# Attention with a decaying state: another order of the same instructions on four engines and in the transfer queue, and the state's update in two column halves of the array

## The chip, the core and the metric

The kernel runs on one core of a Trainium2 chip. The metric is the device time of one execution in microseconds (us), from the first to the last instruction and what lies around it. The core has TensorE (matrix products and weight loads), VectorE, ScalarE, GpSimd, and SyncE, whose queue issues the transfers between memory and the core here. Each engine works through its own instructions in their order. They wait for one another by semaphores alone.

## What is computed

Four batches, 8 heads, 768 tokens, 48 numbers per head. The first stage is an attention with a complex state that decays at every token; two feed-forward stages follow, which the change does not touch.

```python
def _attn_ref(q, k, v, a_re, a_im):
    mag = np.sqrt(a_re * a_re + a_im * a_im)
    scale = np.minimum(mag, 0.999) / (mag + 1e-06)
    a_re_n, a_im_n = (a_re * scale, a_im * scale)
    for t in range(S):
        ar, ai = (a_re_n[:, :, t, :, None], a_im_n[:, :, t, :, None])
        new_re = ar * S_re - ai * S_im
        new_im = ar * S_im + ai * S_re
        kv = np.einsum('bhd,bhe->bhde', k[:, :, t], v[:, :, t])
        S_re, S_im = (new_re + kv, new_im)
        y[:, :, t] = np.einsum('bhd,bhde->bhe', q[:, :, t], S_re)
    return y

def reference(**kwargs):
    attn_out = _attn_ref(**attn_kwargs)
    x = attn_out.transpose(0, 2, 1, 3).reshape(B * S, H * D)
    x = _moe_ref(x=x, **moe_kwargs)       # each token through one of 8 experts
    return _moe2_ref(x=x, **moe2_kwargs)  # h = max of three products, h @ w_out
```

## The kernel before

**Tiles and pairs.** Attention cuts the tokens into 24 tiles of 128 (6 chunks of 4 batches; tile n is chunk n // 4 of batch n % 4). Two neighbouring tiles, 2j and 2j+1, are pair j, and all that is 768 wide is done for a pair at once. There are 12 pairs.

**What is done for a pair or tile**, with the names used below and the lines of the kernel before:

- The gate's logarithm and phase (pair): clamp a_re (L458, `are`), its logarithm (L275), `inverse_a_re` (ScalarE L277, `rinv`), the tangent a_im / a_re (GpSimd L353, `tan`), its square, called tangent_squared (VectorE L477, `tsq`), log_max (L464), log_magnitude (L483), log_gate (L490), and the phase by arctan (L302). From pair 2 on VectorE adds the carry of an earlier pair to the phase (L507).
- Running sums over tokens (tile), by products with a triangular matrix: the phase sum (TensorE L603) and the decay sum (L607). ScalarE rounds the turns (whole_turns, L252) and VectorE subtracts them (frac, L437). ScalarE makes the decays R and Rinv (L245, L246).
- Sine and cosine (pair, ScalarE L310, L314, `wave`), and q and k times the decays (VectorE L499, L500).
- The products Qcs and Kcs of q and k with sine and cosine (tile, VectorE L447; k_parts and q_parts are their names after the change).
- TensorE turns them over (L535, L541), four heads at a time; ScalarE copies them out as QT and KT (L235, L237); TensorE makes the scores, four heads at a time (L551); VectorE masks them (L364). Both halves use one PSUM bank each.
- The state's update (TensorE L583 to L593, one product per head into `psU`). VectorE takes it out of PSUM (take_update, L367 to L382): it adds the state and writes `fresh`, of which there are two buffers, one for even and one for odd tiles. GpSimd then multiplies `fresh` with the decay of the chunk, which gives the new state (L338 to L345). take_update of tile n, from tile 6 to 19, waits until GpSimd has multiplied tile n-2, whose buffer it writes.
- The outputs (TensorE L554 to L574), in column halves: even heads land in partitions 0 to 47, odd ones in 64 to 111. VectorE copies them (copy_y, L386), TensorE turns them back (L581), VectorE copies x (L394, L395), SyncE stores it (L178), ScalarE sums its squares (L259).

**What sets the order.** It is written out by hand, one loop per engine over `it`, with three stages: the front of pair `it` (gate and phase), the middle of pair `it-1` (decays, sine and cosine, products), the back of pair `it-2` (turns, scores, outputs, update). TensorE's order per tile is `slot` (L609 to L624).

**SyncE** (L188 to L222) issues in each turn four loads of a (`load_a`, after tangent_squared), the carry, a row of decays to memory and back, a store of x, two loads of v (`load_v`, when the outputs that read the old v are made), four loads of q and k (`load_qk`, when the products that read the old ones are made), another store of x. q, k, v and a have two buffers each. A load of v for a pair covers both its tiles.

Of the kernel before, what the change touches and what calls it, by code (L numbers as in the profile page):

```python
# [32 lines left out]
def gated_attention(nc, q, k, v, a_re, a_im, emb, tau, x_rows, ident, router, flag, xo, x_out, load_weights):  # L33
# [35 lines left out]
    with ExitStack() as ctx:  # L69
# [12 lines left out]
        ln_sq, t_sq, dec = sb("log_re_sq_max", [P, NP]), sb("tangent_sq_max", [P, NP]), sb("decay", [D2, NU, H])  # L82
        most, fine, good, ones = sb("most", [P, 2]), sb("fine", [P, 2]), sb("good", [P, 1]), sb("ones_j", [P, 1])
        kept = sb("kept", [D2, NU * H])
# [9 lines left out]
        Qcs, Kcs = sb("Qcs", [P, 3, H, D2]), sb("Kcs", [P, 3, H, D2])  # L94
        QT, KT = sb("QT", [D2, 2, H, P]), sb("KT", [D2, 2, H, P])
        score = sb("score", [P, H, P])
        state, fresh = sb("state", [D2, B, H, D]), sb("fresh", [D2, 2, H, D])
# [5 lines left out]
        psQ = banks[0][0:D2].rearrange("c (h p) -> c h p", h=HH)  # L103
        psK = banks[1][0:D2].rearrange("c (h p) -> c h p", h=HH)
# [3 lines left out]
        psU = banks[5][0:D2, 0:DM].rearrange("c (h e) -> c h e", h=H)  # L108
# [32 lines left out]
        def stages(it):  # L141
            front = it if it < NP else None
            middle = it - 1 if 1 <= it <= NP else None
            back = it - 2 if 2 <= it < NP + 2 else None
            return front, middle, back

        ROUNDS = NP + 3
# [10 lines left out]
        def _(sp):  # L158
            def load_a(j):
                for u in range(2):  # L160
# [4 lines left out]
            def load_qk(j):  # L165
                for u in range(2):
# [4 lines left out]
            def load_v(j):  # L171
                for u in range(2):
                    sp.dma_start(vt[:, j % 2, u].rearrange("p (h d) -> p h d", h=H),
                                 tokens(v, 2 * j + u)).then_inc(s_v[j % 2], 16)

            def store_x(n):
                sp.wait_ge(x_copied, n + 1)
                sp.dma_start(x_tile(n), xo[:, n % 2]).then_inc(x_out[n % 2], 16)  # L178
# [9 lines left out]
            for it in range(ROUNDS):  # L188
                f, m, r = stages(it)
                if f is not None and f + 2 < NP:  # L190
                    sp.wait_ge(tsq_done, f + 1)
                    load_a(f + 2)
                if m is not None and m + 2 < NP:
                    sp.wait_ge(f_done, 2 * m + 2)
                    if m >= 2:
                        sp.wait_ge(carried, m - 1)
                    sp.dma_start(carry[:, m % 2], frac[P - 1:P].rearrange("p u c -> p (u c)")
                                 ).then_inc(s_carry[m % 2], 16)
                if m is not None:
                    sp.wait_ge(r_done, 2 * m + 2)  # L200
                    sp.dma_start(decay_rows[m].unsqueeze(0), R[P - 1:P].rearrange("p u c -> p (u c)")
                                 ).then_inc(ends_out, 16)
                    sp.wait_ge(ends_out, (m + 1) * 16)
                    for part in range(2):
                        sp.dma_start(dec[part * D:(part + 1) * D, 2 * m:2 * m + 2],
                                     decay_rows[m].rearrange("(u h d) -> d u h", u=2, h=H),
                                     allow_slow_non_contiguous=True).then_inc(s_dec[m % 2], 16)
                if valid(2 * it - 6):
                    store_x(2 * it - 6)
                if m is not None and m >= 2:  # L210
                    sp.wait_ge(y_made, 2 * m - 2)
                    load_v(m)
                if m is not None and m + 2 < NP:
                    sp.wait_ge(k_done, 2 * m + 2)
                    load_qk(m + 2)
                if valid(2 * it - 5):
                    store_x(2 * it - 5)
                if it == 0:
                    sp.wait_ge(zeroed, 1)
                    sp.dma_start(x_rows[B * S:B * S + P], router.zero_rows[:]).then_inc(s_zero, 16)  # L220
                if NP - 3 <= it < NP + 1:
                    load_weights(sp, it - (NP - 3))  # L222
# [6 lines left out]
        def _(act):  # L229
            def copy_out(n, half):  # L230
                w = slice(half * HH, (half + 1) * HH)
                act.wait_ge(q_turned, 2 * n + half + 1)
                if n >= 2:
                    act.wait_ge(y_made, n - 1)
                act.activation(QT[:, n % 2, w], psQ, ACT.Copy).then_inc(q_copied, 1)  # L235
                act.wait_ge(k_turned, 2 * n + half + 1)
                act.activation(KT[:, n % 2, w], psK, ACT.Copy).then_inc(k_copied, 1)  # L237

            def decays(n):
                u = n % 2  # L240
# [7 lines left out]
            def whole_turns(n):  # L248
                act.wait_ge(th_made, n + 1)
# [4 lines left out]
            def square(n):  # L254
                i = row_tile(n)
# [5 lines left out]

            act.wait_ge(s_em, 16)
# [4 lines left out]
            for it in range(ROUNDS):  # L267
                f, m, r = stages(it)
                if f is not None or m is not None:
                    act.preload_act_table_set("natural_log_exp_and_others")  # L270
                if f is not None:
                    act.wait_ge(held, f + 1)
                    if f >= 1:
                        act.wait_ge(l_done, f)
                    act.activation(lnr[:], are[:, f % 2], ACT.Ln).then_inc(ln_done, 1)  # L275
                    act.wait_ge(ln_done, f + 1)
                    act.activation(rinv[:], lnr[:], ACT.Exp, scale=-1.0).then_inc(rinv_done, 1)  # L277
                if r is not None:
                    copy_out(2 * r, 0)
                if m is not None:  # L280
                    decays(2 * m)
                if f is not None:
                    act.wait_ge(tsq_done, f + 1)
                    act.activation(tsq[:], tsq[:], ACT.Ln, bias=1.0).then_inc(h_done, 1)
                if valid(2 * it - 6):
                    square(2 * it - 6)
                if r is not None:
                    copy_out(2 * r, 1)
                if m is not None:
                    whole_turns(2 * m + 1)  # L290
                if f is not None:
                    act.wait_ge(lm_done, f + 1)
                    act.activation(rinv[:], lnr[:], ACT.Exp, scale=-1.0, bias=log_eps[:]).then_inc(ze_done, 1)
                if m is not None:
                    decays(2 * m + 1)
                if f is not None or m is not None:
                    act.preload_act_table_set("trig_and_small")
                if f is not None:
                    act.wait_ge(tan_done, f + 1)
# [59 lines left out]
        def _(dve):  # L359
# [7 lines left out]
            def take_update(n):  # L367
                c, b = place(n)
                if c == NCH - 1:
                    return  # L370
# [1332 lines left out]
```

## Time and profile before

| | |
|---|---|
| three runs | 952.77, 953.26, 958.42 us; median 953.26 |
| the profiled run | 953.12 us, its span 951.4 us |
| TensorE busy over the span | 844.9 us, 89% |
| VectorE, ScalarE, GpSimd | 483.7 us (51%), 372.8 us (39%), 121.9 us (13%) |
| mean granted clock of TensorE | 0.955 |
| attention | from the start to about 294 us |

The shares are means over stages with different limits: routing follows at 294 us, the experts from about 315, the last stage after them. A timeline row has its start, its time, engine, line, operation, tiles, shapes and count; in brackets stands the idle time of the engine before it and who ended it. Matmuls are pipelined: a row of several lasts from the start of the first to the modelled end of the last, so the distance between the starts of two groups is what the first one costs. A 32-bit matmul is two instructions in the counts. The granted clock is 1.00 at 2.4 GHz and 0.50 at 1.2 GHz.

### The profile page before, as it was taken

To read this page: it belongs to the slowest core of one execution; us is meant where nothing else is said; L and a number is where in the kernel's file an instruction comes from. 1 tells how busy PE (TensorE), PEld (TensorE's weight loads), DVE (VectorE), ACT (ScalarE), POOL (GpSimd) and SP (SyncE) were. 2 spreads that over 40 slices of the span, in tenths; PEclk is the share of its full clock that TensorE was granted. 3 is DMA by queue.
4 is the path that set the end of the run, shared out by engine and by line. 5 is a ranking of instruction groups with operands and counts; after the bars stand their busy time and mean duration, and the time that the engine had idled before them with its cause. 6 is when DMAs were issued, how large, how long until landed. Compare 5 with 4: busy or idle time off the path is not lost. (4 is left out here: it accounts for less than half of the span.)

```text
span 951.4 us, 15427 instructions
## 1 busy us (share of the span) xinstructions
PE 844.9 (89%) x5232; PEld 742.8 (78%) x5233; DVE 483.7 (51%) x755; ACT 372.8 (39%) x583; POOL 121.9 (13%) x182
## 2 busy tenths in 40 slices
PE   1487989999883699999999999939999999999996
PEld 0376878888782589999999999828888888888886
DVE  4678788788666656445544533234333333333322
ACT  5777767777753424432443222142211111111110
POOL 4100111121010222122222221100000000000000
PEclk9699999899997799999999999959999999999999
DMA  8545555556540365144243410020101010100000
GB/s 175 112 89 103 119 107 101 110 108 155 172 118 19 95 245 181 37 181 167 66 171 126 133 49 28 26 75 1 34 17 50 18 50 17 50 8 25 8 25 34
DMA packets 171874, 80.96 MB, mean 85 GB/s; under 512 B 146292, under 2 KB 164604, under 8 KB 171816
## 3 DMA queue, kind: packets, MB, share of 16 engines
q1 hardware_dynamic: 167848, 68.00, 27.1%
q0 software_dynamic: 3968, 12.19, 3.8%
q8 instruction: 36, 0.59, 0.3%
q14 instruction: 22, 0.18, 0.1%
HBM read 64.38 MB, written 15.77 MB: 84 GB/s over the span
## 5 line engine op out<-in xcount | busy, mean ns | idle before, releaser
L1501 PE MATMUL fbank<-yT,wc 128*128 128x512 f32 x972 | 228.8, 394 | 1.4 <-DVE yT L1551 1.4
L1501 PEld LDWEIGHTS fbank<-yT,wc 128*128 128x128 f32 x972 | 182.5, 189 | 39.7 <-DVE yT L1551 1.8
L957 PE MATMUL ebank<-w_part,xT 128*128 x558 | 137.6, 400 | 2.0 <-DVE xT L1085 1.4
L986 PE MATMUL ebank<-w_part,hidT 128*128 x744 | 134.3, 336 | 2.8 <-DVE hidT L1096 2.8
L986 PEld LDWEIGHTS ebank<-w_part,hidT 128*128 128x128 f32 x744 | 129.7, 188 | 5.9 <-issue 3.4
L957 PEld LDWEIGHTS ebank<-w_part,xT 128*128 128x128 f32 x558 | 103.8, 190 | 23.8 <-issue 2.6
L1042 ACT ACTIVATE hidT<-ebank 128x512 fp32r<-128x512 f32 x62 | 33.7, 596 | 154.2 <-PE ebank L971 154.1
L1487 PE MATMUL fbank<-wo,hm 128*128 128x384 f32 x432 | 79.8, 337 | 4.4 <-DVE hm L1555 2.2
L1487 PEld LDWEIGHTS fbank<-wo,hm 128*128 128x128 f32 x432 | 75.8, 188 | 7.3 <-DVE ob L1578 3.1
L1530 ACT ACTIVATE top<-fbank 128x512 f32<-128x512 f32 x36 | 21.5, 598 | 147.8 <-PE fbank L1501 147.8
L1562 DVE TENSOR_TENSOR top<-fbank,top 128x512 f32<-128x512 f32 x36 | 24.9, 691 | 102.0 <-PE fbank L1501 102.0
L551 PE MATMUL bank<-QT,KT 96*128 96x128 f32 x384 | 57.9, 296 | 20.5 <-DVE score L364 19.3
L551 PEld LDWEIGHTS bank<-QT,KT 96*128 96x128 f32 x384 | 49.4, 201 | 27.5 <-ACT QT L235 16.7
L1109 DVE COPY yb<-ebank 128x384 f32<-128x384 f32 x31 | 17.2, 556 | 85.1 <-PE ebank L986 85.1
L1080 DVE TENSOR_TENSOR w_part<-wbuf,w_part x14 | 46.9, 3352 | 11.5 <-ACT w_part L1027 11.5
L1565 DVE TENSOR_TENSOR top<-fbank,top 128x512 f32<-128x512 f32 x36 | 24.9, 692 | 47.2 <-PE fbank L1501 47.2
L1519 ACT ACTIVATE yT<-fbank 128x512 fp32r<-128x512 f32 x18 | 10.8, 599 | 93.3 <-PE fbank L1475 93.3
L1089 DVE TENSOR_SCALAR hid<-ebank 128x512 f32<-128x512 f32 x31 | 21.4, 689 | 47.9 <-PE ebank L957 47.9
L1096 DVE TENSOR_TENSOR hidT<-ebank,hidT 128x512 fp32r<-128x512 f32 x62 | 39.9, 684 | 11.5 <-ACT hidT L1042 11.2
L1578 DVE TENSOR_SCALAR ob<-fbank,token_gate 128x384 f32<-128x384 f32 x24 | 14.8, 618 | 53.9 <-PE fbank L1487 53.9
L603 PE MATMUL bank<-phi,causal_turn 128*128 128x384 f32 x48 | 24.0, 586 | 17.2 <-ACT phi L302 17.2
L1027 ACT ACTIVATE w_part<-wbuf x14 | 39.0, 2786 | 0.0
(207 smaller groups left out, 1237.7 us busy)
## 6 DMA issues: line engine op xcount, KB each, us to landing
wbuf<-in_moe_w_dram SPq DMA_DIRECT2D x16, 1536.0 KB, 7.6
are<-in_a_re_dram SPq DMA_DIRECT2D x24, 192.0 KB, 3.4
aim<-in_a_im_dram SPq DMA_DIRECT2D x24, 192.0 KB, 3.6
qt<-in_q_dram SPq DMA_DIRECT2D x24, 192.0 KB, 3.6
kt<-in_k_dram SPq DMA_DIRECT2D x24, 192.0 KB, 3.7
vt<-in_v_dram SPq DMA_DIRECT2D x24, 192.0 KB, 3.6
x_rows<-xo SPq DMA_DIRECT2D x24, 192.0 KB, 2.5
yt<-y_rows SPq DMA_DIRECT2D x6, 768.0 KB, 4.6
```

Of the source, the lines that this page charges most:

```text
L551: ins = pe.matmul(psS[:, h], KT[:, n % 2, h0 + h], QT[:, n % 2, h0 + h], start=True, stop=True)
L603: pe.matmul(psT, causal_turn[:], phi[:, u], start=True, stop=True).then_inc(th_made, 1)
L957: ins = pe.matmul(psH[b][:], xT[x_part][:, p, k], w1s[w_part][:, bass.ds(half, 1), k, b * BANK:(b + 1) * BANK].rearrange("p a f -> p (a f) ...
L986: ins = pe.matmul(psY, hidT[h_part][:, c], w2s[w_part][:, bass.ds(half, 1), c].rearrange("p a d -> p (a d)"), start=n + c == 0, stop=n == ...
L1027: act.activation(half_of(parts[HI], n), half_of(stage, n), ACT.Copy).then_inc(done, 1)
L1042: act.activation(hidT[HI][:, b * CB:(b + 1) * CB], psHT[b], ACT.Copy).then_inc(hT_hi, 1)
L1080: dve.tensor_tensor(half_of(parts[LO], n), half_of(stage, n), half_of(parts[HI], n), ALU.subtract).then_inc(done, 1)
L1096: dve.tensor_tensor(hidT[LO][:, b * CB:(b + 1) * CB], psHT[b], hidT[HI][:, b * CB:(b + 1) * CB], ALU.subtract).then_inc(hT_lo, 1)
L1487: ins = pe.matmul(psO, hm[a][:, p, f, t * P:(t + 1) * P], wo[b][:, f], start=n + f == 0, stop=n == 2 and f == FC - 1)
L1501: ins = pe.matmul(psU[f % 2][j][:], wc[a][:, j, k, f * P:(f + 1) * P], yT[b][:, p, k], start=n + k == 0, stop=n == 2 and k == KD - 1)
L1562: dve.tensor_tensor(top[:, f % 2], psU[f % 2][1][:], top[:, f % 2], ALU.max).then_inc(u_two, 1)
L1565: dve.tensor_tensor(top[:, f % 2], psU[f % 2][2][:], top[:, f % 2], ALU.max).then_inc(u_max, 1)
```

## The change

Each engine's loop is written anew as a row of named steps over `p`, with n = 2p. The steps are those of before; what differs is which of them stand next to which, and how many turns ahead the front runs. The core of the diff:

```diff
@@ SyncE
+            for p in range(-2, NP + 2):
+                n = 2 * p
+                store_x(n - 4)
+                if 2 <= p + 4 < NP:
+                    load_a(p + 4)
+                if 0 <= p + 1 < NP - 2:
+                    load_carry(p + 1)
+                if has(p + 1):
+                    store_decay(p + 1)
+                store_x(n - 3)
+                if 2 <= p + 2 < NP:
+                    load_qk(p + 2)
+                if 2 <= p + 1 < NP:
+                    load_v(p + 1)
+                if has(p + 1):
+                    load_decay(p + 1)
...
@@ ScalarE, a part of the new loop
+                if has(p):
+                    sine(p)
+                if has(p + 1):
+                    phase(p + 1)
...
+                copy_out(n - 1, 1)
+                if has(p + 2):
+                    log_a_re(p + 2)
+                square(n - 5)
+                whole_turns(n + 2)
+                if has(p + 2):
+                    inverse_a_re(p + 2)
+                copy_out(n, 0)
...
@@ GpSimd
-            for it in range(ROUNDS):
-                f, m, r = stages(it)
-                if valid(2 * it - 6):
-                    update(2 * it - 6)
-                if f is not None:
-                    pool.wait_ge(rinv_done, f + 1)
-                    pool.tensor_tensor(tan[:], aim[:, f % 2], rinv[:], ALU.mult).then_inc(tan_done, 1)
-                if valid(2 * it - 5):
-                    update(2 * it - 5)
+            for p in range(-2, NP + 1):
+                if has(p + 2):
+                    tangent(p + 2)
+                update(2 * p - 2)
+                update(2 * p - 1)
@@ VectorE, the first half of the new loop
+                if has(p + 1):
+                    log_gate(p + 1)
+                copy_x(n - 4)
+                k_parts(n)
+                if 2 <= p + 1 < NP:
+                    add_carry(p + 1)
+                q_parts(n)
+                mask(n - 1, 0)
+                take_update(n)
+                copy_y(n - 2)
+                frac_turns(n + 2)
+                if has(p + 2):
+                    log_max(p + 2)
...
+                if has(p + 3):
+                    hold_a_re(p + 3)
+                mask(n - 1, 1)
+                k_parts(n + 1)
+                if has(p + 2):
+                    tangent_squared(p + 2)
...
@@ TensorE
                 for h in range(H):
-                    ins = pe.matmul(psU[:, h], Kcs[:, n % 3, h], vt[:, n // 2 % 2, n % 2, h * D:(h + 1) * D],
-                                    start=True, stop=True)
+                    for part in range(2):
+                        ins = pe.matmul(psU[part * SLOT:part * SLOT + D, h], Kcs[:, n % 3, h, part, 0:D],
+                                        vt[:, n // 2 % 2, n % 2, h * D:(h + 1) * D], start=True, stop=True)
                 ins.then_inc(u_made, 1)
...
+            for p in range(-1, NP + 2):
+                n = 2 * p
+                update(n)
+                phase_sum(n + 2)
+                decay_sum(n + 2)
+                turn_qk(n, 0)
+                turn_back(n - 3)
+                scores(n - 1, 1)
+                phase_sum(n + 3)
+                turn_qk(n, 1)
+                decay_sum(n + 3)
+                scores(n, 0)
+                outputs(n - 1)
+                turn_qk(n + 1, 0)
+                update(n + 1)
+                scores(n, 1)
+                turn_back(n - 2)
+                turn_qk(n + 1, 1)
+                scores(n + 1, 0)
...
+                outputs(n)
```

The two halves of the state (the sine's and the cosine's) now lie in partitions 0 to 47 and 64 to 111, so Qcs, Kcs, QT, KT, `state`, `fresh`, `decay` and `psU` are 112 wide where they were 96, with a gap of 16 that GpSimd (for Qcs, Kcs and `decay`) and VectorE (for `psU`) fill once at the start.

SyncE, in the middle of attention, from the second half of the loads of a on. `are` and `aim` are a, `qt`, `kt`, `vt` are q, k, v. Before:

```order
L162 DMA are<-in_a_re_dram 128x8x48
L162 DMA aim<-in_a_im_dram 128x8x48
L197 DMA carry<-frac 1x16x48
L201 DMA decay_rows<-R 1x768
L205 DMA decay<-decay_rows 48x16x1 x2
L178 DMA x_rows<-xo 128x384
L173 DMA vt<-in_v_dram 128x8x48 x2
L168 DMA qt<-in_q_dram 128x8x48
L168 DMA kt<-in_k_dram 128x8x48
L168 DMA qt<-in_q_dram 128x8x48
L168 DMA kt<-in_k_dram 128x8x48
L178 DMA x_rows<-xo 128x384
```

The same place after the change:

```order
L159 DMA are<-in_a_re_dram 128x8x48
L159 DMA aim<-in_a_im_dram 128x8x48
L182 DMA carry<-frac 1x16x48
L186 DMA decay_rows<-R 1x768
L198 DMA x_rows<-xo 128x384
L168 DMA qt<-in_q_dram 128x8x48
L168 DMA kt<-in_k_dram 128x8x48
L168 DMA qt<-in_q_dram 128x8x48
L168 DMA kt<-in_k_dram 128x8x48
L175 DMA vt<-in_v_dram 128x8x48 x2
L191 DMA decay<-decay_rows 48x16x1 x2
L198 DMA x_rows<-xo 128x384
```

The loads of v and of the decays have moved behind those of q and k.

GpSimd, from its first tangents to the multiply of the state (`state<-fresh,decay`) for tiles 4 to 6 before, and 4 to 7 after. Before:

```order
L353 TENSOR_TENSOR tan<-aim,rinv 128x768 x5
L343 TENSOR_TENSOR state<-fresh,decay 96x384
L353 TENSOR_TENSOR tan<-aim,rinv 128x768
L343 TENSOR_TENSOR state<-fresh,decay 96x384 x2
L353 TENSOR_TENSOR tan<-aim,rinv 128x768
```

After:

```order
L375 TENSOR_TENSOR tan<-aim,rinv 128x768 x6
L384 TENSOR_TENSOR state<-fresh,decay 112x384 x2
L375 TENSOR_TENSOR tan<-aim,rinv 128x768
L384 TENSOR_TENSOR state<-fresh,decay 112x384 x2
L375 TENSOR_TENSOR tan<-aim,rinv 128x768
```

The tangent of a pair stood between the multiplies of an even and an odd tile, and now stands ahead of both.

VectorE, around the take of an even tile's update (`fresh<-bank,state`), in a pair in the middle. Before:

```order
L437 SCALAR_TENSOR_TENSOR frac<-turn,bank 128x384
L386 COPY yT<-bank 112x512
L458 TENSOR_SCALAR are<-are 128x768
L364 TENSOR_TENSOR score<-bank,causal 128x512
L464 ISA unread,log_re_sq_max<-lnr 128x768
L464 ISA log_re_sq_max 128x1
L382 TENSOR_TENSOR fresh<-bank,state 96x384
L364 TENSOR_TENSOR score<-bank,causal 128x512
L477 ISA tsq,tangent_sq_max<-tan 128x768
```

After:

```order
L538 SCALAR_TENSOR_TENSOR phi<-carry,phi 1x768
L500 TENSOR_TENSOR Qcs<-qt,wave 128x16x48
L405 TENSOR_TENSOR score<-bank,causal 128x512
L425 TENSOR_TENSOR fresh<-bank,state 112x384
L430 COPY yT<-bank 112x512
L488 SCALAR_TENSOR_TENSOR frac<-turn,bank 128x384
L517 ISA unread,log_re_sq_max<-lnr 128x768
L517 ISA log_re_sq_max 128x1
L512 TENSOR_SCALAR are<-are 128x768
L405 TENSOR_TENSOR score<-bank,causal 128x512
L500 TENSOR_TENSOR Kcs<-kt,wave 128x16x48
L521 ISA tsq,tangent_sq_max<-tan 128x768
```

The take now stands right behind the products and the first mask, and copy_y, frac, the clamp and a product stand between it and tangent_squared, where one mask stood.

## Rows read from the trace of the kernel before

**Rows 1.** Table by stretches: stretch, engines' busy us and counts, granted clock, DMA share, GB/s

```profile
120.00:140.00 20.00, 17.39 (x179) 15.53 (x178) 15.74 (x28) 16.29 (x28) 3.47 (x3) 1.00 0.54 107
```

**Rows 2.** VectorE's timeline: first products of pairs 0, 1, 10, 11; the last x

```profile
35.74 0.96 DVE L447 TENSOR_TENSOR Qcs<-qt,wave 128x768 f32<-128x768 f32 x1 [2.51 <-ACT wave L314]
36.62 0.95 DVE L447 TENSOR_TENSOR Kcs<-kt,wave 128x768 f32<-128x768 f32 x1
...
54.12 0.96 DVE L447 TENSOR_TENSOR Qcs<-qt,wave 128x768 f32<-128x768 f32 x1 [2.02 <-ACT wave L314]
...
249.18 0.96 DVE L447 TENSOR_TENSOR Qcs<-qt,wave 128x768 f32<-128x768 f32 x1 [1.42 <-ACT wave L314]
...
267.58 0.96 DVE L447 TENSOR_TENSOR Qcs<-qt,wave 128x768 f32<-128x768 f32 x1 [1.89 <-ACT wave L314]
...
294.14 0.18 DVE L395 TENSOR_REDUCE raw_logits<-bank 128x8 f32<-128x32 f32 x1
```

**Rows 3.** TensorE's timeline: a tile at full clock, from one update group to the next

```profile
104.31 1.48 PE L591 MATMUL bank<-vt,Kcs 128*96 128x48 f32 x16
105.63 1.12 PE L551 MATMUL bank<-QT,KT 96*128 96x128 f32 x8
...
108.33 0.81 PE L603 MATMUL bank<-phi,causal_turn 128*128 128x384 f32 x2
...
109.72 0.43 PE L568 MATMUL bank<-QT,state 96*48 96x128 f32 x4
...
111.62 1.16 PE L551 MATMUL bank<-QT,KT 96*128 96x128 f32 x8
...
113.49 1.48 PE L591 MATMUL bank<-vt,Kcs 128*96 128x48 f32 x16
```

**Rows 4.** TensorE's timeline: the score group behind the wait for a mask, three pairs

```profile
94.80 1.40 PE L551 MATMUL bank<-QT,KT 96*128 96x128 f32 x8 [3.07 <-DVE score L364]
...
137.78 1.13 PE L551 MATMUL bank<-QT,KT 96*128 96x128 f32 x8 [1.90 <-DVE score L364]
...
181.11 2.05 PE L551 MATMUL bank<-QT,KT 96*128 96x128 f32 x8 [1.60 <-DVE score L364]
```

**Rows 5.** Groups by line, shapes apart, 0 to 420 us: busy us, mean ns | idle before

```profile
L364 DVE TENSOR_TENSOR score<-bank,causal 128x512 f32<-128x512 f32 x48 | 32.8, 683 | 7.0 <-PE bank L551 6.8
...
L353 POOL TENSOR_TENSOR tan<-aim,rinv 128x768 f32<-128x768 f32 x12 | 21.8, 1815 | 82.4 <-ACT rinv L277 82.4
...
L343 POOL TENSOR_TENSOR state<-fresh,decay 96x384 f32<-96x384 f32 x16 | 17.2, 1077 | 133.8 <-PE bank L572 133.8
...
L437 DVE SCALAR_TENSOR_TENSOR frac<-turn,bank 128x384 f32<-128x384 f32 x24 | 13.3, 553 | 16.5 <-ACT turn L252 16.5
...
L277 ACT ACTIVATE rinv<-lnr 128x768 f32<-128x768 f32 x12 | 10.1, 844 | 0.4
```

**Rows 6.** SyncE's timeline (transfer issues), and v's row of the page's transfer table

```profile
16.72 3.85 SPq L173 DMA_DIRECT2D vt<-in_v_dram  x4
...
130.19 0.37 SPq L162 DMA_DIRECT2D are<-in_a_re_dram  x1
...
133.70 0.66 SPq L197 DMA_DIRECT2D carry<-frac  x1
134.48 0.36 SPq L201 DMA_DIRECT2D decay_rows<-R  x1
...
137.15 0.53 SPq L178 DMA_DIRECT2D x_rows<-xo  x1
137.72 1.21 SPq L173 DMA_DIRECT2D vt<-in_v_dram  x2
145.12 0.37 SPq L168 DMA_DIRECT2D qt<-in_q_dram  x1
...
147.68 1.15 SPq L178 DMA_DIRECT2D x_rows<-xo  x1
...
vt<-in_v_dram SPq DMA_DIRECT2D x24, 192.0 KB, 3.6
```

More of the change, by code:

```diff
@@ L139, in gated_attention, with has @@
         block = ctx.enter_context(nc.Block())
[L141 to L147, printed above, removed]
+        def has(j):
+            return 0 <= j < NP
         def valid(n):
@@ L329, in _ @@
             pool.memset(causal[:], 1.0)
+            pool.memset(dec[:], 1.0)
+            for cs in (Qcs, Kcs):
+                pool.memset(cs[:, :, :, 0, D:SLOT], 0.0)
             pool.memset(causal_turn[:], 1.0 / TURN).then_inc(filled, 1)
@@ L420, in judge @@
             def judge():
+                for i in range(2):
+                    dve.wait_ge(s_dec[i], NP // 2 * 32)
                 dve.tensor_scalar(kept[:], dec[:].rearrange("c n h -> c (n h)"), DECAY_MIN, None, ALU.is_ge)
@@ new lines, in q_parts, with k_parts, hold_a_re, log_max @@
+            def q_parts(n):
+                parts(n, Qcs, qt, q_done)
+            def k_parts(n):
+                parts(n, Kcs, kt, k_done)
+            def hold_a_re(j):
+                dve.wait_ge(s_a[j % 2], (j // 2 + 1) * 64)
+                dve.tensor_scalar(are[:, j % 2], are[:, j % 2], 1.0 / AR_MAX, AR_MAX, ALU.max,
+                                  ALU.min).then_inc(held, 1)
+            def log_max(j):
+                dve.wait_ge(ln_done, j + 1)
+                dve.tensor_tensor_reduce(unread[:], lnr[:], lnr[:], 1.0, 0.0, ALU.mult, ALU.max, ln_sq[:, j:j + 1])
@@ new lines, in _ @@
+            for p in range(-3, NP + 2):
+                n = 2 * p
+                if has(p + 1):
+                    log_gate(p + 1)
[8 more added lines that the diff above has]
+                frac_turns(n + 2)
+                if has(p + 2):
+                    log_max(p + 2)
+                if p == -2:
+                    finish_turning()
+                if has(p + 3):
+                    hold_a_re(p + 3)
+                mask(n - 1, 1)
+                k_parts(n + 1)
+                if has(p + 2):
+                    tangent_squared(p + 2)
+                frac_turns(n + 3)
+                copy_x(n - 3)
+                q_parts(n + 1)
+                if has(p + 2):
+                    log_magnitude(p + 2)
+                mask(n, 0)
+                if has(p + 1):
+                    decay_q(p + 1)
+                take_update(n + 1)
+                if p == NP - 1:
+                    judge()
+                copy_y(n - 1)
+                mask(n, 1)
+                if has(p + 1):
+                    decay_k(p + 1)
+                if p == NP:
@@ L529, in turn_qk @@
             def turn_qk(n, half):
+                if not valid(n):
+                    return
                 h0 = half * HH
+                pe.wait_ge(k_done, n + 1)
+                if 2 * n + half > 0:
+                    pe.wait_ge(k_copied, 2 * n + half)
+                for h in range(HH):
+                    ins = pe.transpose(psK[:, h], Kcs[:, n % 3, h0 + h].rearrange("p a s -> p (a s)")[:, 0:WIDE], ident[:])
+                ins.then_inc(k_turned, 1)
                 pe.wait_ge(q_done, n + 1)
@@ L534, in turn_qk @@
                 for h in range(HH):
-                    ins = pe.transpose(psQ[:, h], Qcs[:, n % 3, h0 + h], ident[:])
+                    ins = pe.transpose(psQ[:, h], Qcs[:, n % 3, h0 + h].rearrange("p a s -> p (a s)")[:, 0:WIDE], ident[:])
                 ins.then_inc(q_turned, 1)
-                pe.wait_ge(k_done, n + 1)
-                if 2 * n + half > 0:
-                    pe.wait_ge(k_copied, 2 * n + half)
-                for h in range(HH):
-                    ins = pe.transpose(psK[:, h], Kcs[:, n % 3, h0 + h], ident[:])
-                ins.then_inc(k_turned, 1)
             def scores(n, half):
+                if not valid(n):
+                    return
                 h0 = half * HH
```

371 lines of the change are left out of this document (167 added, 204 removed).

## The prediction

> **What bounds the kernel now.** I read the page's busy shares first. TensorE is busy for 89% of the span, but that is a mean over three stages, and the diff touches only the first, attention. So I then read the table by stretches, the timeline of each engine, the waits, and last the SyncE queue's timeline. A stretch in the middle of attention [rows 1] shows four nearly equal loads: TensorE 17.4 of 20 us, VectorE 15.7, ScalarE 16.3. No engine is full. The kernel works on pairs of token tiles; the first Qcs product of a pair marks it [rows 2]: pair 0 at 35.74, pair 1 at 54.12, pair 10 at 249.18, pair 11 at 267.58, and the last x is out of PSUM at 294.3. Nine pairs (1 to 9) take 195.1 us, 21.7 each.
>
> What would a pair take if nothing waited? On TensorE a tile without a stall takes 9.18 us (113.49 - 104.31), a pair 18.4 [rows 3]. VectorE needs 15.7/20 x 21.7 = 17.1 us, ScalarE 17.7 by the same sum. So an order can gain 21.7 - 18.4 = 3.3 us per pair at most, some 35 us in all. These are TensorE's waits for a mask, with [1.60] to [3.07] us each, and the half clock that follows some of them [rows 4]. The scores group after the wait takes 1.13 us in one pair, 2.05 in another.
>
> **What the change does, part by part.** Nearly every instruction stays; I price order, then the new halves.
>
> *A cycle through the transfer queue.* This carries the forecast. In the new order TensorE begins a pair with the state's update of its even tile, and that waits for the pair's v. Behind it in TensorE's queue stands the phase sum; behind that hangs a chain over all engines, which ends in the next v's transfer. Its links from the landing of one v to the next, for pairs 3 to 7:
> TensorE update 1.3 and a mode switch 0.1 (105.63 - 104.31), phase sum 0.8 [rows 3]; ScalarE rounds the turns (half as wide as inverse_a_re, 0.4), then inverse_a_re 0.85; GpSimd tangent 1.8, then its multiply of the state, 0.85 to 1.1, say 1.1 [rows 5]. Now VectorE may take the update. It then does seven more: copy_y, frac, log_max, clamp, a mask, k_parts, tangent_squared. Frac takes 0.55, and I take the clamp like it; mask and copy take 0.68 each; three are 768 wide, 0.95 each like the products of [rows 2]. With the take (0.55) that is 5.9; neighbours overlap by 0.08 (the second product starts 0.88 after the first), which leaves 5.3. Sum: 1.4 + 0.8 + 0.4 + 0.85 + 1.8 + 1.1 + 5.3 = 11.6 us.
> That releases SyncE, which must now issue in a row: four loads of a 3.5 (133.70 - 130.19), carry 0.8, decay row 0.4, an x store 0.6, four loads of q and k, and only then v [rows 6]. q and k take 2.6 unhurried (147.68 - 145.12); in the opening burst, where the transfers push back, four issues take 3.85. The second v issue starts 0.6 to 0.95 after the first, and lands 3.6 us later, up to 3.9. Low end: 3.5 + 0.8 + 0.4 + 0.6 + 2.6 + 0.6 + 3.6 = 12.1; high end 14.0. All ten transfers now come in one burst, where before v's pair stood apart from q and k by 7 us (137.72 to 145.12), so I take 13.0, the middle.
> The cycle is 11.6 + 13.0 = 24.6 us, against 21.7 now. No engine is full in it: the queue behind one v is.
>
> *The tangent ahead of the state.* It is a part of the cycle, with a price of its own. `fresh` has two buffers, so VectorE's take of tile n waits for GpSimd's multiply of tile n-2. Before, that multiply stood ahead of the pair's tangent; now it stands behind. VectorE reaches the take 3.2 us after the pair's first product begins (three products at 0.87 pitch, a mask at 0.6). The multiply is done 1.0 + 1.4 + 0.8 + 0.4 + 0.85 + 1.8 + 1.1 = 7.3 us after it. So VectorE waits 4.1 us in pairs 3 to 9, if v is early; 17.1 + 4.1 = 21.2 us per pair. Pairs 1 and 2 have no such wait: theirs is the cycle without ScalarE's inverse, GpSimd and three of VectorE's. By mask(n-1,1), which waits for TensorE at 5.8 us, it is 5.8 + 0.6 + 0.9 + 1.0 = 8.3, plus 13.0 = 21.3. Pair 8 issues no a: 24.6 - 3.5 + 0.5 (its carry waits for frac) = 21.6. Pair 9 waits for no later v at its end: 10.2 us to the start of tangent_squared, then 0.9 and VectorE's rest of the pair (twelve instructions, 8.6) make 19.7.
>
> *Ends.* To the first product the same chain stands in both: 35.7. Pair 0 has no masks or x in it before: after, product 1.0, update at half clock 2.6, phase sum 1.5, ScalarE 1.2, tangent 1.8, square 1.0 and VectorE's rest 6.4 give 15.5 (18.4 now). Pair 10 is TensorE's: 18.4 less two updates (2.6), and 0.3 of waits: 16.1 (18.4 now). The tail from pair 11 on has better filled gaps: transposes 3.5, five turn-backs 4.35, five score groups 4.9, three and a part of outputs at 1.9, 7.2, and 2.3 for the last mask and copies: 22.3 (26.7 now).
>
> *The halves.* The update's 16 instructions per tile (82 ns each) become 32 of 48 columns. The trace has no such form with 48 moving columns. Bounds: no cheaper than a full overlap of the halves, 0.66 us; no dearer than the output products in halves, which have 128 moving columns, 1.90 us for 32 with both switches [rows 3]. I take 1.3, since half as many weight columns per instruction in twice as many instructions load the same columns. A gain isn't excluded: -0.66, a loss up to +0.6 per pair in the cycle. The even update follows outputs, so shares their mode; the odd one enters and leaves alone, 0.1 each. VectorE's and ScalarE's copies get 112 partitions in place of 96, at the same free size: 0.68 is also what 112x512 takes in copy_y, so nothing. GpSimd's new memsets and that of psU lie ahead of the first clamp, under the transfer of the first a.
> The page TensorEngine Tiling (Array Packing) of the Trainium skill, section Tiling Modes, says that tiles load weights and multiply in parallel, and that a change of mode drains the array. By it the update would come near 0.66 us and the odd one would pay the drain; the rows' 1.90 us for 32 agree with halves that overlap, but say nothing on 48 moving columns.
>
> **The sum** (us): 35.7 + 15.5 + [21.3 + 21.3 + 5 x 24.6 + 21.6 + 19.7 = 206.9] + 16.1 + 22.3 = 296.5, against 294.3: +2.2. To this comes the clock. TensorE is through a pair about 21.6 us after its v, so it waits some 3.0 for the next one, and 2.4 for frac inside the pair. Before, one wait of 3.07 was followed by slow groups, one of 1.90 wasn't, one of 1.60 was [rows 4]. If the fall hits the update and phase sum behind v, the cycle grows by up to 2.1. The old 294.3 holds four falls; I add 2.5 for the new one having more. The routing and expert stages follow unchanged; the last load of expert weights still begins in attention's last pair. Against the profiled run's 953.1 (span 951.4; median of three 953.3) that is 953.1 + 2.2 + 2.5 = **958 us**.
>
> **Rivals.**
> 1. *The transfers don't bind* (v lands in time, say because SyncE gets through faster or q and k push back less). For it: v's landing must come 3.4 us earlier, and the low end gives only 0.9. Then the wait on GpSimd rules: 35.7 + 15.5 + 2 x 18.5 + 7 x 21.2 + 16.1 + 22.3 = 275.0, that is 934 us.
> 2. *The order works as drawn*, TensorE-bound at 18.5 per pair: 35.7 + 15.5 + 9 x 18.5 + 38.4 = 256.1, 915 us. Against it stand both waits above.
> 3. *The clock falls at every wait for v* (the slower side). Place: the update and phase sum at a pair's head. Price 2.1 us in each of seven cycles, 14.7: 953.1 + 2.2 + 14.7 = 970 us. It decides as soon as a wait of about 3.0 is always enough; for it speaks 3.07, against it 1.90. The Trainium skill's page TensorE: Matmul & The Clock Gate (What's actually happening) says that activity releases a throttled clock and idleness brings it back; the rows at 2.05 and 1.13 us for one group agree.
> 4. *The halves overlap fully*: 0.66 less in seven cycles and pair 0's, -5: 953 us. This is the tiling page's result.
>
> **How the numbers follow.** Forecast 0.50 (own range 948 to 970: 12.1 to 14.0 for the transfers is -6 to +7 over seven cycles, the halves' dear bound +4), rival 1 0.15, rival 2 0.08, rival 3 0.17, rival 4 0.10. About 1% (9.5 us) is what a measurement tells from no change. Faster by more (under 943.7): 0.15 + 0.08 + 0.02 = 0.25. Slower by more (over 962.8): 0.17 and 0.16 of the forecast, 0.33. Same: 0.42. The range takes rival 1's 934 and rival 3's 970 with a little beyond: 931 to 972, leaving out rival 2 and some 0.1 of the dear ends.
>
> **What would show each step.** In the profile after: the period of pairs 3 to 7 by the first Kcs product, 24.6 (21.2 under rival 1, 18.5 under 2). Before each even update TensorE idle on v's transfer, and VectorE idle before `fresh` on GpSimd, 7 to 8 us in my case, 4 under rival 1. The v loads issued right behind q and k. Update: 32 instructions in 1.3 us. Pair 11's product to the last x in 22.3. Wrong would be the forecast if TensorE waits for k_parts and not v at a pair's head, or if the tangent comes so early that VectorE doesn't wait on GpSimd.

## The result, and the profile after

| | before | after |
|---|---|---|
| median (runs) | 955.38 us (4 runs, 952.77 to 958.42) | 966.88 us (4 runs, 965.69 to 971.25) |
| profiled run | 953.12 us | 971.25 us |
| end of attention in it | 294.3 us | 309.8 us |

The ratio is 1.0125, 95% interval 1.0083 to 1.0167: slower by 11.5 us between the medians. That is more than the 1% that the forecast set as its bound, though the interval's lower end lies just under it. The profiled run is after's longest, 4.4 us above its median. Of the 18.1 us between the profiled runs, attention has 15.5; the 2.6 behind it lie in stages that the change does not touch, and were not looked into.

The row by stretches, columns as in [rows 1]:

```profile
120.00:140.00 20.00, 14.26 (x156) 11.55 (x157) 11.02 (x20) 11.07 (x23) 4.25 (x3) 0.91 0.32 61
```

TensorE has fallen from 17.39 to 14.26 us of 20, VectorE from 15.74 to 11.02 and ScalarE from 16.29 to 11.07: these three stand still longer. The first product of pairs 0, 1, 2, 3, 8, 9, 10, 11 and the last x, on VectorE's timeline (compare [rows 2]):

```profile
34.70 0.96 DVE L500 TENSOR_TENSOR Kcs<-kt,wave 128x768 f32<-128x768 f32 x1 [1.38 <-ACT wave L314]
51.15 0.96 DVE L500 TENSOR_TENSOR Kcs<-kt,wave 128x768 f32<-128x768 f32 x1
70.83 0.95 DVE L500 TENSOR_TENSOR Kcs<-kt,wave 128x768 f32<-128x768 f32 x1
92.37 0.94 DVE L500 TENSOR_TENSOR Kcs<-kt,wave 128x768 f32<-128x768 f32 x1
222.31 0.94 DVE L500 TENSOR_TENSOR Kcs<-kt,wave 128x768 f32<-128x768 f32 x1
249.01 0.94 DVE L500 TENSOR_TENSOR Kcs<-kt,wave 128x768 f32<-128x768 f32 x1
270.08 0.94 DVE L500 TENSOR_TENSOR Kcs<-kt,wave 128x768 f32<-128x768 f32 x1
285.83 0.96 DVE L500 TENSOR_TENSOR Kcs<-kt,wave 128x768 f32<-128x768 f32 x1 [0.28 <-ACT wave L314]
309.64 0.18 DVE L441 TENSOR_REDUCE raw_logits<-bank 128x8 f32<-128x32 f32 x1
```

Pairs 1 to 9 take 218.9 us (270.08 - 51.15) where they took 195.1. One turn of the cycle, from all engines' timeline:

```profile
176.15 1.52 PE L670 MATMUL bank<-vt,Kcs 128*48 128x48 f32 x32 [4.17 <-issue]
177.60 1.65 PE L684 MATMUL bank<-phi,causal_turn 128*128 128x384 f32 x2
179.29 0.49 ACT L264 ACTIVATE turn<-bank 128x384 f32<-128x384 f32 x1 [4.97 <-PE bank L684]
179.67 0.84 ACT L284 ACTIVATE rinv<-lnr 128x768 f32<-128x768 f32 x1
180.59 1.81 POOL L375 TENSOR_TENSOR tan<-aim,rinv 128x768 f32<-128x768 f32 x1 [14.34 <-ACT rinv L284]
182.35 0.83 POOL L384 TENSOR_TENSOR state<-fresh,decay 112x384 f32<-112x384 f32 x1
183.32 0.56 DVE L425 TENSOR_TENSOR fresh<-bank,state 112x384 f32<-112x384 f32 x1 [9.09 <-POOL state L384]
187.67 0.95 DVE L521 CUSTOM_DVE_ANT_0 tsq<-tan 128x768 f32<-128x768 f32 x1
188.65 0.39 SPq L159 DMA_DIRECT2D are<-in_a_re_dram  x1
...
192.48 0.91 SPq L182 DMA_DIRECT2D carry<-frac  x1
...
194.40 0.38 SPq L168 DMA_DIRECT2D qt<-in_q_dram  x1
...
197.22 1.93 SPq L175 DMA_DIRECT2D vt<-in_v_dram  x2
```

It closes with the next even update (TensorE's timeline; a later pair's, at full clock, below it):

```profile
202.14 1.07 PE L670 MATMUL bank<-vt,Kcs 128*48 128x48 f32 x32 [4.33 <-issue]
203.13 1.65 PE L684 MATMUL bank<-phi,causal_turn 128*128 128x384 f32 x2
...
251.25 0.93 PE L670 MATMUL bank<-vt,Kcs 128*48 128x48 f32 x32 [1.22 <-issue]
252.11 0.91 PE L684 MATMUL bank<-phi,causal_turn 128*128 128x384 f32 x2
```

"Issue" is the label of a wait that the profile cannot name; that it is v is shown by the first experiment. VectorE's own stall is in the groups by line, 61.0 us in 7 waits on GpSimd:

```profile
L425 DVE TENSOR_TENSOR fresh<-bank,state 112x384 f32<-112x384 f32 x16 | 8.8, 551 | 63.1 <-POOL state L384 61.0 <-PE bank L670 2.1
```

### The profile page after: what moved, and what is told of

Read it like the earlier page. It is cut to its first block and busy times, and to the rows that moved or that the text cites. A ratio compares the mean times of both kernels' runs of the same rounds, so it can differ in the third digit from the quotient of the medians.

```text
span 969.5 us, 16217 instructions
## 1 busy us (share of the span) xinstructions
PE 840.4 (87%) x5552; PEld 734.0 (76%) x5553; DVE 481.0 (50%) x756; ACT 377.1 (39%) x583; POOL 125.9 (13%) x185
## 5 line engine op out<-in xcount | busy, mean ns | idle before, releaser
L670 PE MATMUL bank<-vt,Kcs 128*48 128x48 f32 x640 | 21.9, 230 | 42.5 <-issue 32.3
L670 PEld LDWEIGHTS bank<-vt,Kcs 128*48 128x48 f32 x640 | 19.4, 143 | 47.0 <-issue 35.8
L624 PE MATMUL bank<-QT,KT 112*128 112x128 f32 x384 | 52.1, 279 | 0.1
L624 PEld LDWEIGHTS bank<-QT,KT 112*128 112x128 f32 x384 | 47.7, 192 | 4.9 <-issue 1.5
L684 PE MATMUL bank<-phi,causal_turn 128*128 128x384 f32 x48 | 28.3, 679 | 25.6 <-DVE frac L488 14.1
```

Of the source, the lines that this page charges most:

```text
L624: ins = pe.matmul(psS[:, h], KT[:, n % 2, h0 + h], QT[:, n % 2, h0 + h], start=True, stop=True)
L670: ins = pe.matmul(psU[part * SLOT:part * SLOT + D, h], Kcs[:, n % 3, h, part, 0:D], vt[:, n // 2 % 2, n % 2, h * D:(h + 1) * D], start=Tru ...
L684: pe.matmul(psT, causal_turn[:], phi[:, u], start=True, stop=True).then_inc(th_made, 1)
```

## The experiments

The theory: a cycle through v's place in SyncE's queue sets pairs 2 to 9, GpSimd's order lengthens it, and the clock falls at each wait for v. The rivals: the loss is in the engines' orders as such, in GpSimd's turn alone, or the clock is off the path. All kernels but halves_only are edits of the changed one; ratios are against the kernel before. Diffs are against the changed kernel, whose lines are: update L670, phase sum L684, take L425, GpSimd's tangent L375 and multiply L384.

### The queue and GpSimd's order

**v_first**: v ahead of the loads of a.

```diff
                 store_x(n - 4)
+                if 2 <= p + 1 < NP:
+                    load_v(p + 1)
                 if 2 <= p + 4 < NP:
                     load_a(p + 4)
...
-                if 2 <= p + 1 < NP:
-                    load_v(p + 1)
```

> Changed kernel with one edit: SyncE issues the two loads of v ahead of the four loads of a, not behind those of q and k. My theory (the queue behind one v sets the pair): v then leaves when the outputs that free its buffer are made, 14 us after the last v landed, and lands at 18.5; the wait before the even update goes, and the pair falls from 26.0 to the 21.2 of VectorE with its wait on GpSimd: about 938 us. Rival A (GpSimd's order alone holds the pair): the wait on v only moves to another place, 960 to 967. Rival B (bandwidth binds, the order of issue doesn't matter): 967.

Measured 955.22 us, ratio 1.0008 (0.9987 to 1.0029). The wait at the pair's head is gone, so "issue" (the label that names no engine) was v there. But only 11.7 us came back of some 29 expected: VectorE's take met another wait.

```profile
169.15 0.56 DVE L425 TENSOR_TENSOR fresh<-bank,state 112x384 f32<-112x384 f32 x1 [5.55 <-DMA decay<-decay_rows]
```

The decays' load, last in SyncE's burst, is now what is late. Such waits are 20.9 us in 4, and GpSimd's 13.7 in 3.

**state_first**: GpSimd multiplies the state of the even tile ahead of the tangent.

```diff
+                update(2 * p - 2)
                 if has(p + 2):
                     tangent(p + 2)
-                update(2 * p - 2)
                 update(2 * p - 1)
```

> Changed kernel with one edit: GpSimd multiplies the state of the even tile ahead of the pair's tangent, as before the change. My theory: the chain from v to tangent_squared loses the wait for inverse, tangent and multiply, 12.5 us to about 8.8, but the transfers' 13.4 stay: pair 22.2 to 22.8, about 944 us, with TensorE still waiting for v at each pair's head. Rival A (GpSimd's order alone): the pair at 18.5 to 19.5, 920. Rival B (bandwidth): 967.

Measured 945.13 us, 0.9914 (0.9885 to 0.9942), as expected: VectorE now waits for TensorE's update (19.5 us in 8) and no longer for GpSimd, so the inverse and tangent have left the cycle, but v still ends it, 23.0 and 22.2 us apart here in place of 26:

```profile
142.51 1.52 PE L670 MATMUL bank<-vt,Kcs 128*48 128x48 f32 x32 [3.58 <-issue]
...
165.46 1.52 PE L670 MATMUL bank<-vt,Kcs 128*48 128x48 f32 x32 [2.64 <-issue]
...
187.62 0.93 PE L670 MATMUL bank<-vt,Kcs 128*48 128x48 f32 x32 [3.07 <-issue]
```

**both**: the two edits together.

> Changed kernel with both edits, v's loads first and the state ahead of the tangent. My theory: neither wait is left, the pair is TensorE's and VectorE's, 18.5 to 19.5, 920 to 926 us; the decays' load, still last in the queue, may become the next wait. If the two edits only save once what they share: 938.

Measured 950.36 us, 0.9953 (0.993 to 0.9975): 24 us or more above what I expected, and slower than state_first alone by 5.2 us between the medians (their fastest runs overlap). With v and the state early, the take stands waiting for its decays, 31.9 us in 7:

```profile
166.91 0.56 DVE L425 TENSOR_TENSOR fresh<-bank,state 112x384 f32<-112x384 f32 x1 [5.44 <-DMA decay<-decay_rows]
```

The decays' load is last of SyncE's burst in both kernels. But the burst now begins with v, and v waits for the outputs that free its buffer, so all that stands behind v waits with it: the decays' load begins 15.4 us after the end of tangent_squared (172.21 to 187.62) and not 10.6 (188.62 to 199.20 in the changed kernel).

```profile
172.13 0.08 DVE L521 DVE_READ_ACCUMULATOR2_ANT tangent_sq_max<- 128x1 f32 x1
...
176.49 2.09 SPq L175 DMA_DIRECT2D vt<-in_v_dram  x2
...
187.62 1.23 SPq L191 DMA_DIRECT2D decay<-decay_rows  x2
```

It had been on the edge before, hidden by v's lateness.

**urgent**: both, with SyncE's burst ordered by need.

```diff
                 store_x(n - 4)
+                if 2 <= p + 1 < NP:
+                    load_v(p + 1)
+                if 0 <= p + 1 < NP - 2:
+                    load_carry(p + 1)
+                if has(p + 1):
+                    store_decay(p + 1)
                 if 2 <= p + 4 < NP:
                     load_a(p + 4)
-                if 0 <= p + 1 < NP - 2:
-                    load_carry(p + 1)
                 if has(p + 1):
-                    store_decay(p + 1)
+                    load_decay(p + 1)
                 store_x(n - 3)
                 if 2 <= p + 2 < NP:
                     load_qk(p + 2)
-                if 2 <= p + 1 < NP:
-                    load_v(p + 1)
-                if has(p + 1):
-                    load_decay(p + 1)
```

> GpSimd takes the even update ahead of the tangent (as in state_first), and SyncE's burst of a pair runs by need: x, v, the carry, the decay row's store, the four a, the decay's load, x, then the four of q and k. Nothing of the work is left out. Theory (what is left after the turn of v and of GpSimd's two operations is the place of the decay's load behind q and k, 31.9 us of VectorE's waits in 7 in the run that had both): those waits go, nothing else of length stands in a pair of that run, so a pair falls from about 24.2 us towards the 18.5 to 19.5 us of VectorE's own work: 915 to 930 us. Rival A (the load is late because the transfers themselves are slow at that time, whatever their turn): VectorE still waits 3 us or more in most pairs, 940 to 950 us. Rival B (q and k, now last, come late for the next pair's products): TensorE or VectorE waits for qt or kt, 935 to 950 us.

Measured 914.41 us, ratio 0.9564 (0.9528 to 0.9601), faster than both kernels. The same stretch as in [rows 1]:

```profile
120.00:140.00 20.00, 19.31 (x234) 16.90 (x231) 19.77 (x31) 18.37 (x31) 4.61 (x3) 1.00 0.71 139
```

VectorE is busy for 19.77 of 20 us, the clock stays at 1.00, and a pair takes 18.37 us (its products begin at 122.72 and 196.18, four pairs on). The transfers were slow only by their turn: rival A and rival B fall. So does the rival that the engines' orders as such are the loss, since all of them but GpSimd's are those of the change here.

**queue_only**: urgent's queue, GpSimd's order as in the change.

> The order of SyncE's burst of the run urgent, but GpSimd's order as in the changed kernel (tangent ahead of the even update). Nothing of the work is left out. If the queue's turn alone were enough: within 3 us of urgent. Theory (each of the two delays covers the other): VectorE's waits for the state, 13.7 us in 3 in v_first, grow to about 3 to 5 us in each of 8 pairs, since ScalarE's inverse still comes late in a pair; a pair of 20.5 to 22 us, 930 to 942 us. If it is 950 us or more, GpSimd's order is the larger part by itself.

Measured 940.69 us, 0.9843 (0.9806 to 0.9881), as the theory had it. VectorE waits for the state, 30.4 us in 7:

```profile
178.91 0.56 DVE L425 TENSOR_TENSOR fresh<-bank,state 112x384 f32<-112x384 f32 x1 [4.61 <-POOL state L384]
```

The four corners: 966.9 (neither), 940.7 (queue), 945.1 (GpSimd), 914.4 (both). The queue is worth 26.2 or 30.7 us, GpSimd's order 21.8 or 26.3: two losses of much the same size, which nearly add.

**old_queue**: the engines' orders of the change, SyncE's of the kernel before (decays and v ahead of q and k).

> The changed kernel, engines' orders and halves as they are, but SyncE's burst of a pair in the sequence of the kernel before: four a, carry, the decay row's store, the decay's load, x, v, the four of q and k, x. Nothing of the work is left out. Theory (what matters is that v is queued behind all that waits for tangent_sq_max, not how many of the loads stand between): the a, the carry, the store with its landing and the decay's load take some 8 us from the end of tangent_sq_max, as the 8.6 us of the changed kernel do, so v comes about as late, TensorE waits for it, and the time is 958 to 970 us. Rival (the reordering of the queue by itself is the loss): 935 to 948 us.

Measured 952.40 us, 0.9959 (0.9933 to 0.9984): between the two forecasts, so neither was right on size. v is issued 7.1 us after the first load of a (176.12 to 183.20) and not 8.6 (188.65 to 197.22), TensorE's waits ahead of the even updates shrink to between nothing and 3.14 us (in three pairs the profile names the products and not v), and the fall of the clock comes only at some of them. The queue's reordering in this change is thus worth 14.5 us, more than the whole loss of 11.5: with SyncE's old sequence the engines' new orders come out 3.4 us ahead of the kernel before. The rest of the 26.2 us that queue_only gave back was there in the old sequence too.

### The clock

28, 14 and 8 products of the identity matrix ahead of the even update keep TensorE at work while it waits for v (runs warm, warm14 and warm8). Their results nobody reads. The edit of warm8:

```diff
+                if 2 <= p < 10:
+                    spare = banks[5][0:WIDE, DM:BANK]
+                    pe.wait_ge(u_read, n)
+                    for _ in range(8):
+                        pe.matmul(spare, ident[:, 0:WIDE], ident[:], start=True, stop=True)
                 update(n)
```

> Changed kernel with 28 idle products on TensorE (identity by identity into unused columns of the update's bank, 0.11 us each at full clock) ahead of each even update of pairs 2 to 9, in the wait for v, which is over 4 us. My theory: they end before v lands and cost nothing; if idleness is what halves the clock, update and phase sum take 0.9 and 0.8 in place of 1.45 and 1.65 and the pair falls from 26.0 to 24.6: 956 to 958 us. Rival (the clock's part is small or falls anyway): 966 to 968.

Measured 981.58 us, 1.0304 (1.0252 to 1.0356). The update was back at full clock (0.93 us), but 28 products took 6.37 us, more than the wait, and v had landed long before they ended. As a price for the clock the run says nothing.

> The changed kernel with 14 products of the identity matrix into a spare part of a bank ahead of each even update of pairs 2 to 9 (28 products ran 6.4 us in the run warm, longer than the wait of 3.6 to 5.2 us that they were to fill; 14 are about 3.2 us). They are added work whose results nobody reads. Theory (the clock falls because TensorE stands still before the update, and the slower update and phase sum cost about 1.3 us of each pair): update back to about 0.95 us and phase sum to 0.9, and 955 to 960 us. Rival (the slow clock lies off the path, as the pair waits for v anyway and VectorE comes later): 964 to 968 us, as the changed kernel, though the update is at 0.95 us.

Measured 964.28 us, 1.0105 (1.0056 to 1.0154). From the update to the take is 5.84 us (170.08 to 175.92) in place of 7.17. But the phase sums behind TensorE's wait for frac now ran at the slow clock in two pairs (1.62 us at 177.68, 1.58 at 204.03), and ahead of pairs 7 and 9 the products, 3.31 us, left no wait for v: there they may have run past its landing.

> As warm14, with 8 products of the identity matrix ahead of the even update, some 1.85 us, which should end before v has landed (in warm14 the products ended about 1.6 us behind v's landing, worked out from v's issue at 189.62 us and its landing time of 3 to 4 us, and so gave back what the update and the phase sum gained). Added work whose results nobody reads. Theory (the slow clock costs about 1.3 us of a pair between the update and the take): 952 to 959 us. Rival (another wait of TensorE then meets the slow clock, as the 2.53 us wait for frac did in warm14, and the time stays): 961 to 967 us.

Measured 961.63 us, 1.0056 (1.0037 to 1.0076), between theory and rival. TensorE's timeline, and ScalarE's rounding behind it:

```profile
191.90 2.00 PE L708 MATMUL bank<-ident 128*112 128x128 f32 x16
194.36 0.93 PE L670 MATMUL bank<-vt,Kcs 128*48 128x48 f32 x32 [0.46 <-issue]
195.21 0.91 PE L684 MATMUL bank<-phi,causal_turn 128*128 128x384 f32 x2
...
196.16 0.49 ACT L264 ACTIVATE turn<-bank 128x384 f32<-128x384 f32 x1 [1.82 <-PE bank L684]
```

Its updates of pairs 3 and 8 begin at 96.09 and 219.04 us: 24.6 us a cycle, against 26.1 in the changed kernel (97.78 to 228.38). That is 7.6 us over five cycles. By links, the clock has 5.3 of it: from the update's start to ScalarE's rounding takes 3.14 us in the changed kernel (176.15 to 179.29) and 1.80 in warm8 (194.36 to 196.16), so a full fall costs 1.3 us of a cycle; in two of the five it was smaller. The other 2.4 lie between the end of tangent_squared and the next update, 13.4 to 14.3 us in the one and 12.6 to 13.9 in the other, and that the clock has a part in them isn't shown. The links between are alike to 0.01 us.

The attention of the profiled run is 6.8 us shorter, and the medians differ by 5.3. Ahead of pair 9 the 2.00 us of products last longer than the wait of 1.22 for v, and its update comes 23.8 us after pair 8's in place of 22.9. And the rival was right in part: in four pairs the phase sum behind the wait for frac ran slow now (1.43 us at 250.48 for 0.88), which it had not before.

### The halves

**whole**: the changed kernel with 16 products of 112 weight columns for the update.

```diff
-                    for part in range(2):
-                        ins = pe.matmul(psU[part * SLOT:part * SLOT + D, h], Kcs[:, n % 3, h, part, 0:D],
-                                        vt[:, n // 2 % 2, n % 2, h * D:(h + 1) * D], start=True, stop=True)
+                    ins = pe.matmul(psU[:, h], Kcs[:, n % 3, h].rearrange("p a s -> p (a s)")[:, 0:WIDE],
+                                    vt[:, n // 2 % 2, n % 2, h * D:(h + 1) * D], start=True, stop=True)
```

> Changed kernel with the update in whole products of 112 weight columns (16 instructions per tile) in place of the 32 in column halves; layout and order stay. The changed kernel's trace has 32 in 0.86 us at full clock. My theory: 112 columns cost some 0.09 us each, 1.5 us per tile, 0.6 more in each even update at full clock and more at half: seven cycles, 972 to 975 us. Rival (the halves bring nothing, as I had priced them): 967.

Measured 979.79 us, 1.0244 (1.0193 to 1.0295). The whole update takes 1.68 us at full clock and 3.19 at half, and it stands behind v, at half:

```profile
182.42 3.19 PE L669 MATMUL bank<-vt,Kcs 128*112 128x48 f32 x16 [3.88 <-issue]
```

From its start to the phase sum's it takes 3.0 us where the halves took 1.45. I had priced it near full clock; that is the larger part of why it came out 12.9 us above the changed kernel and not 5 to 8.

**halves_only**: the kernel before with the layout and the halves alone.

> Kernel before with the halves alone: its own order, the state in partitions 0 to 47 and 64 to 111, the update in column halves. My theory: each update falls from 1.32 to 0.86 plus the two mode switches, but in the even tiles TensorE waits for a mask right behind it, so only a part counts: 950 to 954 us. Rival (the halves or the wider tiles are what made the changed kernel slower): 960 or more.

Measured 953.85 us, 0.9996 (0.9976 to 1.0017): no gain, though the update fell there too. TensorE waits longer for the mask instead, 24.8 us in 11 times, which was 19.3 before.

**urgent_whole**: urgent with whole products.

> The run urgent with the state's update as 16 whole products of 112 columns of weight in place of the 32 halves (the extra columns are unused ones of the layout). Theory (in urgent VectorE and TensorE are both near full, VectorE 19.4 and TensorE 19.3 of 20 us, and whole products cost 1.68 us in place of 0.93 twice a pair, +1.5 us a pair, of which some 0.7 us have room): a pair of 19.0 to 19.3 us in place of 18.4, 921 to 928 us. Rival (TensorE's busy time is stretched by waits inside it, VectorE alone sets the pair): within 3 us of urgent, 912 to 917 us.

Measured 916.58 us, 0.9587 (0.9557 to 0.9616), 2.2 us over urgent. TensorE's column now reads 20.00 of 20:

```profile
140.00:160.00 20.00, 20.00 (x198) 18.21 (x197) 19.72 (x31) 17.90 (x30) 5.68 (x3) 1.00 0.65 128
```

A pair takes 18.7 us in place of 18.4. The time is the rival's. The mechanism looks like the theory's, for TensorE's column is full, but VectorE's is nearly so (19.72), and TensorE had more room than I gave it. The same edit is worth 12.9, about 0 and 2.2 us in three orders.

## Why the prediction was right or wrong

The forecast named 958 us with 931 to 972; 966.9 lies inside, 8.9 above the named time and 3 below rival 3's 970. The forecast had held "same" (0.42) likelier than "slower by more than 1%" (0.33), where the medians fell. The mechanism held, and several sizes didn't. By steps, in the profiled run:

- **What bounds the kernel: right.** From pair 2 to 9 TensorE waits for v, 3.6 to 5.2 us (1.2 at pair 9) where I had some 3.0, and SyncE issues v right behind q and k. Putting v early and the state first did break the cycle. Rivals 1 and 2 did not happen in the changed kernel; rival 2's 915 us came with urgent, 914, but with VectorE as full as TensorE, where rival 2 had TensorE alone.
- **The links between v and tangent_squared: right but for the clock.** From the chain above: rounding 0.38 (forecast 0.4), inverse to the tangent's start 0.92 (0.85), tangent 1.76 (1.8), multiply to the take 0.97 (1.1), the take to the end of tangent_squared 5.3 (5.3), from there to the next update 13.5 (13.0), and 13.8 in the mean of pairs 3 to 7.
- **The clock: the largest miss.** I added 2.5 us to the total. It fell behind v in six of eight pairs; the phase sum took 1.65 us and not 0.8. A cycle was 26.1 us, not 24.6. Against the 1.80 us from update to rounding at full clock, the five cycles lost 5.9 us. That warm8, with the clock held up ahead of the update, has cycles of just 24.6 us is luck: the update was priced too dear and the transfers too cheap by much the same. Rival 3's mechanism was the true one; its price of 2.1 was too high (1.3 measured), since the update at half clock takes 1.45 and not 2.6.
- **The update: mis-sized.** 1.3 us forecast, 0.86 measured from start to start (251.25 to 252.11), 27 ns each of 32 instructions. That is nearer to rival 4's 0.66 than to my 1.3, but not its full overlap; the time did not follow, as the clock took it back. The page TensorEngine Tiling (Array Packing) of the Trainium skill, section Tiling Modes, says that different tiles can load weights and multiply in parallel. The rows agree: 27 ns for 48 weight columns is under half of the 82 ns for 96 in [rows 3].
- **The count of pairs 3 to 9: wrong by 3.0 us.** I counted the cycles from one first product to the next, yet the wait of 3.0 ahead of the first v was in no pair. Pair 8 shows it: its v's cycle is short (228.38 to 251.25, 22.9; forecast 21.6), but its product period is 26.7 (222.31 to 249.01), since the next products don't hang on that v.
- **So pairs 3 to 9** came out 13.4 us over the 164.3 forecast (270.08 - 92.37 = 177.7): 7.6 in the five cycles of 26.1 (5.9 for the clock and 4.0 for the transfers, less 2.0 that the update was priced too dear and 0.3 in the rest), 3.0 count, 1.4 as the first product leads v's update by 5.4 and not 4.0, 1.3 in v's last cycle, 0.1 rest.
- **The ends**: start 34.7 (35.7), pair 0 16.45 (15.5), pairs 1 and 2 together 41.2 (42.6), pair 10 15.75 (16.1), tail 24.0 (22.3). The tail's size is off by 1.7, not looked into further.
- **The state's wait: right** in cause, larger in size: 9.1 us in the pair above where I said 7 to 8; it grew with the cycle.
- **One step missing altogether**: the decays' load was moved behind v too, and I gave it no price. In the changed kernel v's lateness hid it, but the runs v_first and both show it as the next wait. Rival 1, v in time and only GpSimd late at 934 us, left it out: v_first, with v in time and the decays late, took 955, and queue_only, with both in time and GpSimd late, 941.

## What to carry to other kernels

When a cycle runs through a transfer queue, price it from landing to landing of the load that closes it, and then ask which load is next late when that one moves: here moving v alone returned 11.7 us, on top of GpSimd's new order it even cost 5.2, and only the order by need (v, carry and decays, what the next pair wants last) with GpSimd's brought 52.5. TensorE, when it waits at each turn of a cycle, pays twice, since its next work may run at half clock; price it at both clocks before choosing. And the price of an edit belongs to its place: the same halves were worth 12.9, 0 and 2.2 us.

## What the runs showed that I had not expected

- The length of a wait doesn't tell by itself whether the clock falls. In state_first the update behind a wait of 2.64 us ran at half clock and one behind 3.07 us at full. In warm8 the phase sum behind the same wait of 2.53 us for frac took 1.62 us at 152.56 and 0.88 at 177.62.
- Products of 48 weight columns and 48 moving columns in two halves cost 27 ns an instruction, against 82 for 96 columns whole in [rows 3].
- In urgent GpSimd's multiply of the state takes 1.00 or 2.15 us beside a VectorE that hardly rests (19.77 of 20 us), against 0.83 for the even tile and 1.65 for the odd one (190.43) in the changed kernel's cycle above, and two of VectorE's operations took 1.75 (log_max, L517) and 1.58 us (log_magnitude, L526) in place of 0.95, each beside work of GpSimd (its tangent from 163.61, its multiply from 152.29). Which of them holds the other up wasn't tried.
